# First head's query halves copied by ScalarE, and the last head's steps in another order

## The edit

In the first head ScalarE copies the queries' low half from partitions 0 to 63 to 64 to 127, where a DMA did it; the key transfers stay. The third tile's scores of that head go to banks 4 and 5 with a third column of `nmax`, directly behind the second tile's, and ScalarE's order around them is another. In the last head the first group's products back go to bank 7, and stand behind the fourth tile's products with the values; those wait for the copy out of bank 6 (`ot_done`) and no longer for the division. The sums of the first batch's gate logits move into steps 4 and 5 of the head before; the second batch's and four small constants for the routing stand at other steps of the last head.

```diff
--- before.py
+++ after.py
@@ -154,7 +154,7 @@
     assert early[0] <= slot1 + 2 * UNIT * 4, early[0] - slot1 - 2 * UNIT * 4
 
     small = [late]
-    nmax = place("nmax", [P, 2], F32, small)
+    nmax = place("nmax", [P, 3], F32, small)
     cmax = place("cmax", [P, 2 * QT], F32, small)
     ceq = place("ceq", [P, 2 * QT, NC], F32, small)
     ccand = place("ccand", [P, 2 * QT, NC], F32, small)
@@ -262,7 +262,7 @@
 
 
 
-        s_ps = [ps[:, 2 * u:2 * u + 2, 0:GW] for u in range(2)]
+        s_ps = [ps[:, 2 * u:2 * u + 2, 0:GW] for u in range(3)]
         pt_ps = ps[:, 4:6, 0:GW]
         ot_ps = ps[:, 6, 0:GW]
         x_bank = [ps[:, n, 0:GW] for n in range(8)]
@@ -271,6 +271,7 @@
         cs_ps = ps[:, 7, 0:GW].rearrange("p (t n) -> p t n", n=P)[:, :, 0:4 * NC]\
             .rearrange("p t (a c) -> p t a c", c=NC)
         ct_ps = ps[:, 7, 0:GW]
+        last_back = ps[:, 7, 0:HALF * BACK].rearrange("p (c d) -> p c d", c=HALF)
         back_ps = ps[:, 6, 0:HALF * BACK].rearrange("p (c d) -> p c d", c=HALF)
 
         rank_ps = ps[:, 5, 0:NT * E].rearrange("p (t e) -> p t e", e=E)
@@ -338,7 +339,8 @@
                 sp.dma_start(qk_t[0:D, u, A1:A1 + 2 * QT, :].bitcast(F32).rearrange("p (a t) n -> p a t n", a=2),
                              high[0:D].unsqueeze(1).broadcast_to([D, 2, QT, P])).then_inc(q_high, 16)
                 sp.wait_ge(low_done, 2 * (h + 1))
-                sp.dma_start(qk_t[D:, u, A1:A1 + QT, :].bitcast(F32), low[0:D]).then_inc(q_low, 16)
+                if h > 0:
+                    sp.dma_start(qk_t[D:, u, A1:A1 + QT, :].bitcast(F32), low[0:D]).then_inc(q_low, 16)
                 sp.wait_ge(ct_done, h + 1)
                 sp.wait_ge(q_low, 16 * (h + 1))
                 sp.dma_start(low[0:D], low[D:]).then_inc(k_low, 16)
@@ -573,6 +575,12 @@
                 act.activation(qk_t[:, h, t:t + HALF, :].rearrange("p t n -> p (t n)"), x_bank[bank], ACT.Copy,
                                scale=qscale[:, 0:1]).then_inc(high_done, 1)
 
+            def first_low_queries():
+
+                act.wait_ge(low_done, 2)
+                act.activation(qk_t[D:, 0, A1:A1 + QT, :].rearrange("p t n -> p (t n)"),
+                               qk_t[0:D, 0, B2:B2 + QT, :].rearrange("p t n -> p (t n)").bitcast(F32), ACT.Copy).then_inc(q_low, 16)
+
             def copy_whole(h, b, bank=7):
 
                 act.wait_ge(low_done, 2 * (h - 1) + b + 1)
@@ -593,11 +601,12 @@
                 act.wait_ge(ct_done, h + 1)
                 act.activation(ct_sb[:], ct_ps, ACT.Copy).then_inc(ct_copied, 1)
 
-            def expo(h, c, u):
+            def expo(h, c, u, k=None):
 
                 act.wait_ge(max_done, QT * h + c + 1)
-                act.activation(prob[:, c, :].rearrange("p (a n) -> p a n", a=2), s_ps[c % 2], ACT.Exp,
-                               bias=nmax[:, c % 2:c % 2 + 1], accum_out=sums[:, u, c:c + 1])\
+                k = c % 2 if k is None else k
+                act.activation(prob[:, c, :].rearrange("p (a n) -> p a n", a=2), s_ps[k], ACT.Exp,
+                               bias=nmax[:, k:k + 1], accum_out=sums[:, u, c:c + 1])\
                     .then_inc(exp_done, 1)
 
             def copy_outputs(n, steps, first):
@@ -636,15 +645,16 @@
             act.wait_ge(const_dve, 1)
             for b in range(2):
                 first_high(0, b, FIRST_BANKS[0][b])
+            first_low_queries()
             copy_cluster_scores(0)
             for b in range(2):
                 first_high(1, b, FIRST_BANKS[1][b])
             copy_key_onehots(0, 0)
             expo(0, 0, 0)
+            expo(0, 1, 0)
             copy_cluster_scores(1)
-            expo(0, 1, 0)
+            expo(0, 2, 0, 2)
             copy_whole(2, 0, 6)
-            expo(0, 2, 0)
             attend(0, 0, True, 3)
             attend(1, 1, False, 3)
             with act.Fori(1, BH // 2 - 2) as i:
@@ -864,9 +874,10 @@
                 dve.tensor_scalar(qk_t[D:D + NC, u, t:t + HALF, :].rearrange("p t n -> p (t n)"),
                                   x_ps[64 * j:64 * j + NC, :], -1.0, 1.0, ALU.mult, ALU.add).then_inc(ohq_done, 1)
 
-            def rowmax(h, c):
+            def rowmax(h, c, k=None):
+                k = c % 2 if k is None else k
                 dve.wait_ge(s_done, QT * h + c + 1)
-                dve.tensor_reduce(nmax[:, c % 2:c % 2 + 1], s_ps[c % 2], AX.XY, ALU.max, negate=True)\
+                dve.tensor_reduce(nmax[:, k:k + 1], s_ps[k], AX.XY, ALU.max, negate=True)\
                     .then_inc(max_done, 1)
 
             def reciprocals(h, u):
@@ -876,7 +887,7 @@
                 dve.reciprocal(rsum[:, 1, :], rsum[:, 0, :]).then_inc(rsum_done, 1)
                 dve.wait_ge(rsum_done, 2 * h + 2)
 
-            def normalise(h, g, direct, early_group):
+            def normalise(h, g, direct, early_group, rows=back_ps):
 
 
                 n = 2 * h + g
@@ -892,17 +903,25 @@
                     parts = [(normal[:, g], slice(0, BACK))]
                 for dst, part in parts:
                     width = part.stop - part.start
-                    last = dve.tensor_tensor(dst, back_ps[:, :, part],
+                    last = dve.tensor_tensor(dst, rows[:, :, part],
                                              rsum[:, 1, c].unsqueeze(2).broadcast_to([P, HALF, width]), ALU.mult)
                 last.then_inc(norm_done, 1)
 
-            def sum_logits(tiles, b, heads=H):
+            def routing_constants():
+                dve.memset(table_f[:], 0.0)
+                dve.tensor_copy(token_hl[:, 0], token_no).then_inc(token_split, 1)
+                dve.wait_ge(token_split, 1)
+                dve.tensor_tensor(token_hl[:, 1], token_no, token_hl[:, 0], ALU.subtract)
+                dve.tensor_copy(slot_b[:], slot_no).then_inc(token_split, 1)
+
+            def sum_logits(tiles, b, heads=H, signal=True):
 
                 dve.wait_ge(spread_done, SPREAD if b else BH)
                 for c in tiles:
                     last = dve.tensor_reduce(glog[:, c, b], glog_h[:, c, b, 0:heads].rearrange("p h e -> p e h"),
                                              AX.X, ALU.add)
-                last.then_inc(glog_done, 1)
+                if signal:
+                    last.then_inc(glog_done, 1)
 
             def attend(h, u, first, ahead):
                 un = 1 - u
@@ -922,7 +941,7 @@
                     if s == 3:
                         reciprocals(h, u)
                     if s == 4:
-                        normalise(h, 0, ahead < 2, first)
+                        normalise(h, 0, ahead < 2, first, back_ps if ahead else last_back)
                     if s == 5 and ahead >= 2:
                         highest_label(h + 2)
                         one_hot(h + 2)
@@ -932,12 +951,13 @@
                         rowmax(h + 1, s - 2)
                     if s == 0 and ahead >= 1:
                         copy_query_onehots(h + 1, 0, un)
+                    if s in (4, 5) and ahead == 1:
+                        sum_logits(range((s - 4) * HALF, (s - 3) * HALF), 0, H, s == 5)
                     if s == 2 and ahead == 0:
-                        sum_logits(range(QT), 0)
-                    if s == 3 and ahead == 0:
+                        routing_constants()
                         dve.wait_ge(norm_done, 2 * h)
                         sum_logits(range(HALF, QT), 1, H - 1)
-                    if s == 4 and ahead == 0:
+                    if s == 5 and ahead == 0:
                         dve.wait_ge(norm_done, 2 * h + 1)
                         sum_logits(range(HALF), 1)
 
@@ -950,7 +970,7 @@
             for j in range(2):
                 copy_query_onehots(0, j, 0)
             for c in range(3):
-                rowmax(0, c)
+                rowmax(0, c, c)
             highest_score(1)
             best_clusters(1)
             rowmax(0, 3)
@@ -963,11 +983,6 @@
                 attend(2 * i + 1, 1, False, 3)
             for ahead in range(3, -1, -1):
                 attend(BH - 1 - ahead, 1 - ahead % 2, False, ahead)
-            dve.memset(table_f[:], 0.0)
-            dve.tensor_copy(token_hl[:, 0], token_no).then_inc(token_split, 1)
-            dve.wait_ge(token_split, 1)
-            dve.tensor_tensor(token_hl[:, 1], token_no, token_hl[:, 0], ALU.subtract)
-            dve.tensor_copy(slot_b[:], slot_no).then_inc(token_split, 1)
 
             dve.wait_ge(back_done, 2 * BH)
             dve.tensor_tensor(glog_h[:, HALF:, 1, H - 1], back_ps[:, :, D:],
@@ -1233,11 +1248,13 @@
                     pe.wait_ge(ohq_done, 2 * (h + 1))
                     for moved in (q_high, q_low, k_low, k_high):
                         pe.wait_ge(moved, 16 * (h + 1))
-                if not (first and c < 2):
+                if first and c == 2:
+                    pe.wait_ge(low_done, 4)
+                elif not (first and c < 2):
                     pe.wait_ge(exp_done, QT * h + c - 1)
                 for a in range(2):
```

(20 more changed lines are left out.)

## The program it belongs to

```python
# q, k, v: (2, 8, 768, 64); centroids: (8, 16, 64)
q_assign = argmax(q_n @ c_n.T); k_assign = argmax(k_n @ c_n.T)      # q_n, k_n, c_n: rows of unit length
scores = scale * q @ k.T, and -1e9 where q_assign != k_assign
attn = exp(scores - max) / (sum + 1e-9)
x = (attn @ v) as rows of (1536, 512)
# mixture of experts: E = 8, w1 (8, 512, 1024), w2 (8, 1024, 512)
e_idx = argmax(x @ w_gate); gate_w = softmax(x @ w_gate)[e_idx]; eom = sigmoid(x @ w_output_gate)
x = gate_w * eom[e_idx] * (relu(x @ w1[e_idx]) @ w2[e_idx])
# dense network: w_in (512, 2048), w_out (2048, 512)
h = x @ w_in; g = h if h >= 1, 0 if h <= -1, else (h + 1) ** 2 / 4
out = g @ w_out
```

## Where the time went without the edit

| what | value |
|---|---|
| median of 3 runs | 829.05 us (828.63 to 830.1) |
| profiled execution, its own time | 828.37 us |
| its span in the trace | 826.6 us |
| granted TensorE clock, mean of the span | 0.987 |
| TensorE busy | 791.2 us, 96% |
| VectorE busy | 458.2 us, 55% |
| ScalarE busy | 373.0 us, 45% |
| GpSimd busy | 329.3 us, 40% |

### One profiled run, no edit

The page is one execution under the profiler, slowest core; times in us unless marked ns, Lnnn a source line. Parts: engine busy times, 40 slices in busy tenths (PEclk is TensorE's granted clock), DMA queues, the critical chain, the costliest instruction groups (busy, mean ns, idle before and its releaser), DMA issues.

```text
span 826.6 us, 13386 instructions
## 1 busy us (share of the span) xinstructions
PE 791.2 (96%) x4270; PEld 666.3 (81%) x4271; DVE 458.2 (55%) x802; ACT 373.0 (45%) x723; POOL 329.3 (40%) x321
## 2 busy tenths in 40 slices
PE   7999999999999839999999999999999999999995
PEld 4898889888898727888888888888888888888884
DVE  5899898889899865221221221334455444554442
ACT  3788878888788644222222322312222322332222
POOL 2345653455433029678766766665000100010001
PEclk9999999999999969999999999999999999999999
DMA  7675667537442157699669769584000100010001
GB/s 158 155 198 139 142 145 162 129 82 174 92 87 63 45 163 273 233 342 373 212 233 359 223 238 364 207 268 140 1 1 0 52 1 0 1 52 1 0 1 51
DMA packets 69494, 114.90 MB, mean 139 GB/s; under 512 B 30288, under 2 KB 33872, under 8 KB 68432
## 3 DMA queue, kind: packets, MB, share of 16 engines
q1 hardware_dynamic: 53648, 70.36, 30.3%
q0 software_dynamic: 15808, 44.04, 16.2%
HBM read 92.37 MB, written 6.29 MB: 119 GB/s over the span
## 4 chain that ended last, share of the span: by engine, by line
PE 89%; DVE 4%; ACT 3%; DMA 2%; issue 1%; POOL 0%; POOLq 0%; SPq 0%; DVEq 0%; ACTq 0%
PE ps L1462 16%; PE ps L1505 15%; PE ps L1429 13%; PE ps L1449 13%; PE ps L1257 7%; PE ps L1273 5%; PE ps L1271 4%; PE ps L1243 4%; PE ps L1244 3%; PE ps L1285 3%; PE ps L1439 2%; DVE p_t L920 1%; PE ps L1207 1%; PE ps L1186 1%; PE ps L1407 1%
## 5 line engine op out<-in xcount | busy, mean ns | idle before, releaser
L406 POOL TENSOR_TENSOR weights<-raw_w,weights 128x2048 fp32r<-128x2048 f32 x34 | 157.1, 4624 | 48.8 <-DMA weights<-in_moe_w 35.5
L1505 PE MATMUL ps<-weights,g_t 128*128 128x512 f32 x576 | 141.1, 394 | 0.8 <-DVE g_t L1122 0.8
L1462 PE MATMUL ps<-y_t,weights 128*128 128x512 f32 x576 | 139.6, 391 | 0.0
L1505 PEld LDWEIGHTS ps<-weights,g_t 128*128 128x128 f32 x576 | 107.3, 188 | 25.3 <-DVE g_t L1122 2.0
L1462 PEld LDWEIGHTS ps<-y_t,weights 128*128 128x128 f32 x576 | 108.0, 188 | 24.0 <-POOL weights L406 0.2
L1429 PE MATMUL ps<-weights,x_t 128*128 x456 | 111.5, 401 | 1.7 <-DVE x_t L1088 1.7
L920 DVE TENSOR_TENSOR p_t<-ps,p_t 128x384 fp32r<-128x384 f32 x192 | 97.7, 550 | 22.0 <-ACT p_t L618 21.2
L1449 PE MATMUL ps<-weights,h_t 128*128 x456 | 109.3, 395 | 0.0
L558 POOL DMA_INDIRECT out<-y_sb,order_u x12 | 11.7, 979 | 237.2 <-ACT y_sb L770 235.3
L618 ACT ACTIVATE p_t<-ps 128x384 fp32r<-128x384 f32 x192 | 83.9, 490 | 43.4 <-PE ps L1257 42.8
L1429 PEld LDWEIGHTS ps<-weights,x_t 128*128 128x128 f32 x456 | 85.5, 191 | 20.2 <-issue 2.3
(11 more groups left out here) (181 smaller groups left out, 1018.9 us busy)
## 6 DMA issues: line engine op xcount, KB each, us to landing
raw_w<-in_moe_w SPq DMA_DIRECT2D x32, 1024.0 KB, 5.7
weights<-in_moe_w POOLq DMA_DIRECT2D x28, 1024.0 KB, 9.5
qk_t<-qk_t SPq DMA_DIRECT2D x48, 192.0 KB, 3.2
qk_t<-qk_t SPq DMA_DIRECT2D x16, 384.0 KB, 4.0
raw_w<-in_moe_w_in SPq DMA_DIRECT2D x4, 1024.0 KB, 5.8
weights<-in_moe_w_in POOLq DMA_DIRECT2D x4, 1024.0 KB, 8.4
raw_w<-in_moe_w_out SPq DMA_DIRECT2D x4, 1024.0 KB, 8.8
weights<-in_moe_w_out POOLq DMA_DIRECT2D x4, 1024.0 KB, 12.4
```

What stands on the lines that cost most here:

```text
L406: pool.tensor_tensor(weights[:, unit % 2, 1, c * CHUNK:(c + 1) * CHUNK], low_chunk(unit, c), high_chunk(unit, c).bitcast(F32), ALU.subtrac ...
L1462: last = mm(ps[:, UP_BANKS[n % 2], :], wi[:, a, k, f * P:(f + 1) * P], y_ts[g % 2][:, b, k, :], start=(k == 0 and j == 0), stop=(k == KC - ...
L1505: last = mm(ps[:, t, :], g_t[:, n % 2, a, t * P:(t + 1) * P], wo[:, b, f, :], start=(f == 0 and j == 0), stop=(f == FC2 - 1 and j == 2))
```

## Expected

Where the change acts, chains and not one engine bound the kernel. The start's 1.35 us plus the last head's 1.65 less 0.1 gave 2.9 us; with a little off for moving waits, 826.3 us, range 825.0 to 828.2 us.

## Timing with the edit

The kernel needs nearly the same time, 0.47% less.

| | before | after |
|---|---|---|
| median of 6 runs each | 829.49 us (828.38 to 830.1) | 825.44 us (824.19 to 826.61) |
| ratio, 95% interval | | 0.9953 [0.9939, 0.9967] |
| profiled execution, its own time | 828.37 us | 824.52 us |
| its span | 826.6 us | 822.7 us |
| TensorE busy | 791.2 us | 789.5 us |

The kernel is faster by 0.47%, which is 3.9 us by the ratio (2.7 to 5.1). Forecast were 826.3 us and, from the 829.05 us known then, a step of 2.75 us. The measured time lies in the forecast's range of 825.0 to 828.2 us, near its lower end, and the step was larger than forecast.

A forecast was written before the change was run, and what follows sets the result against it.

The forecast's parts named there:

- The start of the scores: First head: ScalarE's copy replaces the query transfer, so first scores start at 16.35 instead of 17.26 us, 0.9 us earlier.
- TensorE's own warming as the limit: First head: once keys leave earlier, TensorE's nine warming matmuls, ending at 16.30 us, hold the first scores.
- The keys' transfers: First head: keys' low half leaves at about 10.1 us; the high half waits for the queries' and lands near 15.8 us.
- The third tile's own banks: First head: third tile's scores no longer wait for an exponential, removing VectorE's 1.39 us wait; only 0.45 us comes out.
- The start hands its gain on: Heads after the first: being bound by TensorE, they hand on the start's 1.35 us.
- The last head: Fourth tile's products go ahead of the back products; last transposes start at about 288.65 instead of 290.30 us, 1.65 us earlier.
- a sum moved into the head before: Head before the last: moved sums cost VectorE 0.84 us in two steps; the first falls into idle time, the second may cost 0.1 us.
- The rival, that the moved sums delay VectorE and the second head's transfers eat the start's gain: Second moved sum delays last head's first low halves and rowmax; start's gain lost: about 829.8 us; no separate chance given.

## Afterwards

### Why the prediction was right, and which of its terms were too small

The main cause of the 3.9 us is work on two chains of waits, one at the start and one at the end of the attention. In the first head the key halves no longer queue behind a transfer of query halves (1.20 us), and ScalarE's first two exponentials follow one another, with no copy between them (0.37 us by the chains). In the last head TensorE no longer waits for a division before the fourth tile's products with the values (0.99 us by itself), and VectorE's sums no longer stand ahead of the low halves of probabilities (0.53 us by itself); the remaining 0.3 us need both. Between marks that all kernels share, the profiled executions show 1.57 us at the start (15.90 us before, 14.33 after, from ScalarE's first copy to the second head's first cluster maximum) and 1.78 us at the end (21.50 us before, 19.72 after, from the first products in the last head but one that turn outputs back to the last ones of all). Timed by itself, the first head's part gave 1.2 us (0.4 to 1.9), the last head's 1.8 us (1.1 to 2.6). Everything between and behind shifted as a whole: 248.85 to 248.89 us for the heads, 16.58 to 16.62 us for the routing. The rest of the span's 3.9 us, 0.13 at the first copy, 0.08 in the heads and the routing, and 0.29 in the unchanged dense network, is within what eight profiles scatter in each of these stretches (6.92 to 7.49 us to the first copy, 273.55 to 273.99 us in the dense network) or a few hundredths.

**The start of the scores, forecast 0.9 us earlier: right cause, too small.** The prediction had the queries' low half copied in about 0.9 us, keys leaving at 10.1 us, and as the next limit TensorE's nine warming matmuls (products of constant ones, whose results nobody reads). The copy took 0.84 us, the keys left at 10.02 us, and the chain ran through the warming matmuls to 16.18 us. With the transfer replaced by ScalarE's copy and nothing else, the stretch from the first copy to the cluster maximum took 14.70 us against 15.90: 1.20 us. The Trainium skill, "ScalarE: Activation LUTs", section "What ACT_TABLE_LOAD costs", gives 186 ns + 0.833 ns for each column for an activation with immediate scale and bias, which is an estimate of 0.83 us for 768 columns; the trace agrees. What was mis-sized is the step from TensorE's limit to the first maximum. I let the scores begin at the end of the warming and take as long as they had behind an idle TensorE: 0.99 us from the first score matmul to the maximum. Behind the warming they took 0.75 us (16.18 to 16.93 us), 0.24 less; the first scores' weights were loaded at 15.80 us, while the last warming matmul ran, and with five warming matmuls, behind an idle time of 0.20 us, the step took 0.97 us again. The Trainium skill, "TensorE: Matmul & The Clock Gate", section "Step-by-step: what each phase is for", says that the next weights load while a matmul runs, which this trace shows. So the maximum began at 16.93 us where the forecast led to 17.34: 0.24 us from that, 0.12 because this execution's first loads landed earlier, 0.05 because I had put a gap behind the warming.

**TensorE's own warming as the limit: right, and tested.** With five warming matmuls instead of nine the first maximum came 0.39 us earlier, counted from the first copy, and the query one-hots of VectorE ended last. The keys' transfers were no longer in the chain: the last of them left at 12.30 us and landed 2.6 us later, at 14.9, where the prediction had 15.8. That step was 0.9 us too late, without effect, because the warming ended at 16.18.

**The third tile's own banks, forecast 0.45 us: the size was near, the reason was not.** The prediction had the third tile's scores freed from waiting for an exponential, which takes away a wait of 1.39 us on VectorE, and three exponentials and a copy on ScalarE that leave 0.45 us of it. With ScalarE's copy of the queries alone the stretch to the cluster maximum took 14.70 us, with the new banks and ScalarE's new order as well 14.32 to 14.33: 0.37 us. But the chain to this mark doesn't pass through the third tile. It leads from the first maximum through two exponentials to the fourth tile's scores, in 3.30 us before, 3.29 with the copy of the queries alone and 2.93 after. In the first two ScalarE's copy of the cluster scores, 0.48 us, stands between these exponentials; after, it stands behind them. So the 0.37 us fit ScalarE's order and not the wait that the prediction named, and that 0.45 was near it is luck. That the order alone would give them is argued from the chains; no run has it without the banks.

**The start hands its gain on, as forecast.** From the second head's cluster maximum to the last head but one it took 248.79 to 248.93 us in all eight profiles. In the kernels before and after TensorE was busy for 243 of the 247 us from 24 to 271 us.

**The last head, forecast 1.65 us less 0.1: right cause, 0.2 us too small.** The prediction let TensorE go straight from the fourth tile's products to the last transposes. These came 3.53 us earlier, 1.79 of them in the last head; forecast were 1.65. The 0.1 us that I took off for a sum moved into the head before wasn't paid: from the products back in the middle of that head to those at the next head's second step it took 7.91 us before and 7.93 after. The parts are not independent: the new order alone gave 0.99 us, the moved sums alone 0.53, both 1.78 to 1.82. With the order alone VectorE still did a sum of 0.94 us before the last tile's low halves; with the sums moved alone TensorE still waited 0.99 us for the division.

**The rival, that the moved sums delay VectorE and the second head's transfers eat the start's gain: not seen.** Neither stretch grew. What could hide or feign half a microsecond lies elsewhere: the first 12 expert matmuls, behind the routing, took 4.35 to 5.41 us in eight profiles, at a granted clock that stood at 0.50 (1.2 GHz) in the stretch before them and returned to 1.00 (2.4 GHz) some matmuls later. Take them off the time from the first expert matmul to the dense network, and 228.56 to 228.63 us are left in seven of the eight kernels. In the eighth, with the sums alone moved, 229.89 us are left: a late transfer of weights held ScalarE's cast, and with it the copy that TensorE waited for. Whether the moved sums alone bring that about, one execution doesn't tell.

### What to carry to other kernels

An idle time on an engine is not what its removal is worth: follow the chain to the mark first. Here VectorE's idle time of 1.39 us went and 0.37 us was gained, and the chain shows these on another engine, where a copy of 0.48 us stood between two exponentials. Where two waits lie close together on the way to the same step, removing both can give more than the sum of each: 1.8 us against 1.52 in the last head. A small on-chip move at the head of a chain of transfers can be better made by an engine that stands idle: 0.84 us on ScalarE where the transfer stood in the chain with 4.17 us. Compare changes of a microsecond between marks that both kernels share, not by spans: here the first loads (0.6 us) and the return of TensorE's clock behind the routing (1.1 us) scatter as much as one part of the change is worth.

### What the runs showed of the hardware

- Of 12 matmuls that followed the routing, the same in all kernels, the duration was 4.35 to 5.41 us from execution to execution, against 3.01 us for the next 12. The granted clock was 0.50 from 300 to 310 us in the kernel before, where TensorE was busy for 2.2 of the 10 us, 0.80 from 310 to 320 and 1.00 after. The matmuls started about 427 ns apart at first and about 230 ns apart at the end; in the execution with 4.35 us the distances shortened from the seventh on, in the one with 5.41 us not among the 12.
- ScalarE wrote a copy from partitions 0 to 63 to partitions 64 to 127, 768 columns, in 0.84 us.
- At the same granted clock of 1.00, VectorE's maximum began 0.75 us after TensorE had ended its warming matmuls when the score matmuls followed these directly, and 0.97 and 0.99 us after the first score matmul's start when TensorE had been idle before it.
